# Weighted sums with the steps on partitions, and a new order before the first tile

### Which function is being tuned?

```python
def _attn_ref(q, k, v, i_gate, f_gate, o_gate):
    B, H, S, D = q.shape                      # 2, 8, 768, 40
    for t in range(S):
        kt, vt, qt = (k[:, :, t], v[:, :, t], q[:, :, t])
        m_new = np.maximum(f_gate[:, :, t] + m, i_gate[:, :, t])
        f_stab = np.exp(f_gate[:, :, t] + m - m_new)
        i_stab = np.exp(i_gate[:, :, t] - m_new)
        m = m_new
        C = f_stab[:, :, None, None] * C + i_stab[:, :, None, None] * np.einsum('bhd,bhe->bhde', vt, kt)
        n = f_stab[:, :, None] * n + i_stab[:, :, None] * kt
        h_tilde = np.einsum('bhde,bhe->bhd', C, qt)
        nq = np.einsum('bhd,bhd->bh', n, qt)[:, :, None]
        y[:, :, t] = h_tilde / np.maximum(np.abs(nq), 1.0) / (1.0 + np.exp(-o_gate[:, :, t]))

x = y.transpose(0, 2, 1, 3).reshape(1536, 320)
x = ((x @ w_a) * (x @ w_b)) @ w_out           # inner width 1536
h = x @ w_in                                  # inner width 2048
out = np.maximum(0.01 * h, h) @ w_out2
```

### What was edited?

The weighted sums and the state's part exchange stationary and moving operands: the steps of a chunk come out on the partitions, so the copies of y to SBUF and the transposes of y are gone. The loads, the gates' preparation and the first split of weights stand in another order, and so do the gates (place 0 to places 0, 2 and 6) and the first update (place 5 to place 10). The decays of chunk 0 enter as one product with a spread row.

```diff
-GATES_AT = 0
-UPDATE0_AT = 5
+GATES_PARTS_AT = (0, 2)
+GATES_AT = 6
+UPDATE0_AT = 10
...
             def load_e(c):
-                sp.wait_ge(yt_ready, 2 * c)
-                for b in range(B):
-                    sp.dma_start(qdec[half(b)],
-                                 e_scratch[c - 1:c, H * b:H * (b + 1)].to_broadcast([D, H, L])).then_inc(eab_in, 16)
+                sp.wait_ge(y_ready, 2 * c)
+                for b, rows in enumerate((HALF, D)):
+                    sp.dma_start(qdec[half(b, rows)],
+                                 e_scratch[c - 1:c, H * b:H * (b + 1)].to_broadcast([rows, H, L])).then_inc(eab_in, 16)
...
             sp.dma_start(gates0[:], gates0_d).then_inc(gates0_in, 16)
-            sp.dma_start(gates_row[0:BH], gates_d.rearrange("g c h t -> h g c t")).then_inc(gates_in, 16)
             sp.dma_start(ogate[:], o_d[:, 0]).then_inc(o_in, 16)
+            load_qk(0)
             load_w1(0)
             load_v(0)
+            load_w1(1)
+            load_w1(2)
             sp.dma_start(gates_ch[0:LBH].rearrange("p (g t) -> p g t", t=L),
                          gates_d.rearrange("g c h t -> (c h) g t")).then_inc(gates_ch_in, 16)
-            load_w1(1)
             load_k(0)
...
-            load_w1(2)
             load_w1(3)
...
-            pool.wait_ge(pre0, 6)
-            nc.gpsimd.memset(qdec[32:HALF], 0.0).then_inc(gaps_cleared, 1)
-            pool.wait_ge(gaps_cleared, 1)
+            pool.wait_ge(pre, 1)
...
-            w1_low(0)
-            w1_low(1)
-            pool.wait_ge(pre, 7)
-            w1_low(2)
+            for j in range(6):
+                w1_low(j)
             k_decayed(0)
-            for j in range(3, 9):
+            for j in range(6, 9):
                 w1_low(j)
...
-            act.dma_start(qk[:, 0], qk_d[0]).then_inc(qk_in[0], 16)
+            act.dma_start(gates_row[0:BH], gates_d.rearrange("g c h t -> h g c t")).then_inc(gates_in, 16)
...
-            yt_copy(0, 0)
-            yt_copy(0, 1)
+            nc.scalar.activation(wst0[0:BH], w_row0[0:BH], ACT.Identity,
+                                 bias=a_cum0[0:BH, L - 1:L]).then_inc(pre0, 1)
             w1_high(1)
-            for b in range(B):
-                x0_high(0, slice(b * L, (b + 1) * L), 2 * b)
+            x0_high(0, slice(0, L), 0)
             w1_high(2)
-            act.wait_ge(pre, 4)
-            nc.scalar.activation(ea[0:LBH], a_cum[0:LBH], ACT.Exp).then_inc(ea_done, 1)
-            w1_high(3)
+            x0_high(0, slice(L, CT), 2)
...
                 copy_product(t)
+                if t.n + 3 < NT1:
+                    w1_high(t.n + 3)
                 hidden_high(t)
...
-                if t.n + 4 < NT1:
-                    w1_high(t.n + 4)
...
+            dve.wait_ge(consts_r, 6)
+            nc.vector.tensor_tensor(a_of_head[:].rearrange("p (h t) -> p h t", t=L),
+                                    a_cum0[:].unsqueeze(1).to_broadcast([P, HU, L]),
+                                    head_of[:].unsqueeze(2).to_broadcast([P, HU, L]), ALU.mult).then_inc(a_spread, 1)
...
-                for x in range(HU):
+                for h in range(H):
                     for b in range(B):
-                        for odd in range(2):
-                            h = 2 * x + odd
-                            nc.tensor.matmul(banks[half(odd, DV), yt_bank(c, b), x * L:(x + 1) * L],
-                                             state[half(b), c % 2, h], qdec[half(b), h], start=(x == 0), stop=False,
-                                             skip_group_check=True)
+                        nc.tensor.matmul(y_tile(c, b)[:, h, 0:DV], qdec[half(b), h], state[half(b), c % 2, h],
+                                         start=(h == 0), stop=False, skip_group_check=True)
...
-                for x in range(HU):
-                    for odd in range(2):
-                        h = 2 * x + odd
-                        ins = nc.tensor.matmul(banks[half(odd, DV), yt_bank(c, b), x * L:(x + 1) * L],
-                                               v_tok()[:, H * b + h], wexp[:, c % 2, H * b + h],
-                                               start=(c == 0 and x == 0), stop=(x == HU - 1), skip_group_check=True)
-                ins.then_inc(yt_ready, 1)
-
-            def transpose_y(c, b):
-                pe.wait_ge(yt_copied, 2 * c + b + 1)
-                for x in range(HU):
-                    ins = nc.tensor.transpose(banks[:, y_bank(c, b), x * L:x * L + TWOV],
-                                              yt[0:TWOV, b, x * L:(x + 1) * L], ident[0:TWOV, 0:TWOV])
+                for h in range(H):
+                    ins = nc.tensor.matmul(y_tile(c, b)[:, h, 0:DV], wexp[:, c % 2, H * b + h], v_tok()[:, H * b + h],
+                                           start=(c == 0 and h == 0), stop=(h == H - 1), skip_group_check=True)
                 ins.then_inc(y_ready, 1)
...
-            for x in range(HU):
-                for n in range(4):
-                    rows = slice(QUAD * n, QUAD * (n + 1))
-                    h = QUAD * n + quarter(n).start + x
-                    nc.tensor.matmul(banks[:, quarter(n).start // HU, x * L:(x + 1) * L],
-                                     ident[rows, h:h + 1].to_broadcast([QUAD, P]), a_cum0[rows], start=False,
-                                     stop=False)
...
+            pe.wait_ge(a_spread, 1)
+            for n in QUARTERS0:
+                rows = slice(QUAD * n, QUAD * (n + 1))
+                nc.tensor.matmul(banks[:, quarter(n).start // HU, :], ones[rows], a_of_head[rows], start=False,
                                  stop=True).then_inc(abc_ready, 1)
             scores(0, 0)
             scores(0, 1)
             weighted_sum(0, 0)
             weighted_sum(0, 1)
-            transpose_y(0, 0)
-            transpose_y(0, 1)
```

More of the change, by code:

```diff
@@ L40 @@
 TWO = HALF + D
-TWOV = HALF + DV
 HU = H // 2
@@ L148, in build @@
         head_of = below("head_of_row", HU)
+        a_of_head = below("a_cum_of_head", HU * L)
         under_xs.close()
@@ L167, in build @@
         ogate = sb(att, "o_gate", [P, B, H, D])
-        yt = sb(att, "y_transposed", [P, 2, HU * L])
         state = sb(att, "state", [P, 2, H, DV])
@@ L204, in build @@
         consts_r = sem("consts_r")
-        gaps_cleared = sem("gaps_cleared")
         sel_done = sem("sel_done")
         ones_set = sem("ones_set")
+        a_spread = sem("a_spread")
+        m_copied = sem("m_copied")
         pre0 = sem("pre0")
@@ L225, in build @@
         c_ready = sem("c_ready")
-        yt_ready = sem("yt_ready")
-        yt_copied = sem("yt_copied")
         y_ready = sem("y_ready")
@@ L256, in build, with y_bank @@
         GB = 7
+        GATES = 5
         def s_bank(c, j, b):
             return (4, 7)[b] if c == 0 and j == 1 else 5 + b
-        def yt_bank(c, b):
+        def y_bank(c, b):
             return b if c == 0 else (7, 5)[b]
-        def y_bank(c, b):
-            return 2 + b if c == 0 else 6 + b
         def quarter(n):
@@ L368, in load_a @@
                 if c >= 2:
-                    sp.wait_ge(yt_ready, 2 * (c - 1))
+                    sp.wait_ge(y_ready, 2 * (c - 1))
                 sp.dma_start(wexp[:, c % 2], a_scratch[c - 1:c].to_broadcast([P, BH, L])).then_inc(abc_in[c % 2], 16)
             def load_e(c):
-                sp.wait_ge(yt_ready, 2 * c)
-                for b in range(B):
-                    sp.dma_start(qdec[half(b)],
-                                 e_scratch[c - 1:c, H * b:H * (b + 1)].to_broadcast([D, H, L])).then_inc(eab_in, 16)
+                sp.wait_ge(y_ready, 2 * c)
+                for b, rows in enumerate((HALF, D)):
+                    sp.dma_start(qdec[half(b, rows)],
+                                 e_scratch[c - 1:c, H * b:H * (b + 1)].to_broadcast([rows, H, L])).then_inc(eab_in, 16)
             def load_v(c):
@@ L422, in _ @@
             sp.wait_ge(e_out, 16)
-            sp.wait_ge(gaps_cleared, 1)
             load_e(1)
@@ L548, in o_gate @@
                 ins.then_inc(o_done, 1)
[L550 to L555, removed]
             def x0_high(c, cols, n):
@@ L578, in _, with gates @@
                                      ACT.Exp).then_inc(exp_done, 1)
-            yt_copy(0, 0)
-            yt_copy(0, 1)
+            nc.scalar.activation(wst0[0:BH], w_row0[0:BH], ACT.Identity,
+                                 bias=a_cum0[0:BH, L - 1:L]).then_inc(pre0, 1)
             w1_high(1)
-            for b in range(B):
-                x0_high(0, slice(b * L, (b + 1) * L), 2 * b)
+            x0_high(0, slice(0, L), 0)
             w1_high(2)
-            act.wait_ge(pre, 4)
-            nc.scalar.activation(ea[0:LBH], a_cum[0:LBH], ACT.Exp).then_inc(ea_done, 1)
-            w1_high(3)
+            x0_high(0, slice(L, CT), 2)
+            def gates(part):
+                if part == 0:
+                    act.wait_ge(m_in, 16 * LATER)
+                    act.wait_ge(xs_ready, 2)
```

(73 more changed lines are left out.)

### What did one profiled run look like?

How to read it: one execution, slowest core, us unless ns; L and a number is a source line. 1 busy time by engine, 2 the same in 40 slices (tenths; PEclk the granted TensorE clock), 3 DMA queues, 4 the chain that set the end, 5 groups by cost and what they waited for, 6 DMA issues and landing times.

```text
span 441.8 us, 7473 instructions
## 1 busy us (share of the span) xinstructions
PE 431.6 (98%) x2981; PEld 380.9 (86%) x2981; DVE 199.1 (45%) x355; ACT 171.9 (39%) x349; POOL 106.5 (24%) x88
## 2 busy tenths in 40 slices
PE   6889999999999999999999999999999999999997
PEld 4879999999987888888888888999999999999996
DVE  4652485847357445533322226433344333433342
ACT  3466846272463252223222225333333333333332
POOL 3369945150130030029544440000000000000000
PEclk9999999999999999999999999999999999999999
DMA  8869361443400300042122200000010000010001
GB/s 294 334 237 362 145 237 76 180 135 136 176 1 1 119 3 1 1 152 78 56 70 71 67 33 0 1 0 1 1 61 0 1 0 1 1 60 0 1 1 61
DMA packets 11224, 34.89 MB, mean 79 GB/s; under 512 B 1269, under 2 KB 3493, under 8 KB 9781
## 3 DMA queue, kind: packets, MB, share of 16 engines
q1 hardware_dynamic: 11044, 33.35, 21.1%
q10 hardware_dynamic: 144, 1.05, 0.6%
HBM read 32.31 MB, written 2.05 MB: 78 GB/s over the span
## 4 chain that ended last, share of the span: by engine, by line
PE 96%; DVE 1%; DMA 1%; ACT 1%; issue 0%; DVEq 0%; ACTq 0%
PE banks L1030 50%; PE banks L1068 19%; PE banks L1054 16%; PE banks L894 3%; PE banks L932 3%; PE banks L922 1%; DMA gate_rows<-gates 1%; PE banks L940 1%; PE banks L950 1%; PE banks L908 1%; PE banks L958 1%; ACT w_slots L569 0%; PE banks L973 0%; PE banks L980 0%; DVE weights L672 0%
## 5 line engine op out<-in xcount | busy, mean ns | idle before, releaser
L1030 PE MATMUL banks<-x_parts,w_slots 128*128 128x512 f32 (+1 forms) x984 | 197.1, 350 | 1.7 <-ACT a_copy L598 1.7
L1030 PEld LDWEIGHTS banks<-x_parts,w_slots 128*128 128x128 f32 x984 | 158.8, 189 | 25.1 <-issue 2.2
L598 ACT ACTIVATE a_copy<-banks 128x512 f32<-128x512 f32 (+1 forms) x96 | 52.1, 542 | 132.1 <-PE banks L1030 131.9
L605 ACT ACTIVATE hidden_high<-banks 128x512 fp32r<-128x512 f32 (+1 forms) x96 | 52.3, 545 | 106.3 <-DVE banks L809 66.5
L818 DVE TENSOR_TENSOR hidden_low<-banks,hidden_high 128x512 fp32r<-128x512 f32 (+1 forms) x96 | 60.0, 625 | 58.7 <-ACT hidden_high L605 56.4
L809 DVE TENSOR_TENSOR banks<-banks,a_copy 128x256 f32<-128x256 f32 (+1 forms) x48 | 27.1, 565 | 90.2 <-PE banks L1030 75.5
L811 DVE SCALAR_TENSOR_TENSOR banks<-banks,a_copy 128x512 f32<-128x512 f32 x48 | 33.6, 700 | 69.8 <-ACT a_copy L598 69.8
L1054 PE MATMUL banks<-hidden_high,w_slots 128*128 128x256 f32 (+1 forms) x240 | 64.8, 344 | 0.0
L1068 PE MATMUL banks<-w_slots,hidden_high 128*128 128x320 f32 x216 | 47.8, 308 | 0.0
L1054 PE MATMUL banks<-hidden_low,w_slots 128*128 128x256 f32 (+1 forms) x144 | 47.4, 336 | 0.0
L1054 PEld LDWEIGHTS banks<-hidden_high,w_slots 128*128 128x128 f32 x240 | 41.3, 190 | 5.6 <-issue 0.6
(11 more groups left out here) (108 smaller groups left out, 343.6 us busy)
## 6 DMA issues: line engine op xcount, KB each, us to landing
w_raw<-w SPq DMA_DIRECT2D x12, 576.0 KB, 7.5
qk_buf<-qk SPq DMA_DIRECT2D x5, 1024.0 KB, 6.5
weights<-a_scratch SPq DMA_DIRECT2D x5, 1024.0 KB, 7.0
w_raw<-w SPq DMA_DIRECT2D x9, 352.0 KB, 2.8
w_raw_extra<-w SPq DMA_DIRECT2D x7, 352.0 KB, 5.4
tok_buf<-tok SPq DMA_DIRECT2D x6, 336.0 KB, 4.7
o_gate<-og SPq DMA_DIRECT2D x6, 320.0 KB, 3.4
tok_buf<-tok SPq DMA_DIRECT2D x6, 320.0 KB, 3.9
```

The lines of the kernel that those rows point to most:

```text
L598: act.activation(acp[:, 0:t.size], banks[:, t.bank if t.layer else 0, 0:t.size], ACT.Identity).then_inc(copy_done, 1)
L605: act.activation(hh[:, t.n % 3, 0:t.size], banks[:, t.bank, 0:t.size], ACT.Identity).then_inc(high_done, 1)
L1030: ins = nc.tensor.matmul(banks[:, bank, 0:t.size], w, xs[:, xi, t.cols], start=(n == 0), stop=(n == len(terms) - 1))
```

### What were the times without the change?

| | before |
|---|---|
| median of three runs | 443.51 us |
| profiled execution, its own time | 443.48 us |
| its span | 441.8 us |
| TensorE matmul busy | 431.6 us (98%) |
| VectorE, ScalarE, GpSimd busy | 199.1, 171.9, 106.5 us |
| TensorE's share of the chain that ended last | 96% |
| TensorE's idle time, 0 to 22 us | 4.87 us |
| TensorE's idle time, 22 to 30 us | 2.03 us |
| TensorE's idle time, 30 to 400 us | 0.03 us |
| first matmul of the first tile | 21.85 us |
| mean granted clock of TensorE | 1.00 |

### Did it help?

The edit cost 6.9% of the run time.

The changed kernel takes 473.34 us (470.83 to 477.61, four runs) against 443.44 us: 6.9% slower, ratio 1.0688 with a 95% interval of 1.0620 to 1.0756. That is 29.9 us more. The profiled execution is the slowest of the four, 477.61 us with a span of 475.9 us; before it was 443.48 us with a span of 441.8 us.

What follows compares the result with a forecast made beforehand. TensorE was taken to bound the kernel almost throughout (98% busy); 443.5 + 9.7 for the sums - 1.5 kept at the start = 451.7 us. The prediction was 451.5 us, range 443.8 to 455.0.

Steps and rivals of the forecast that it cites:

- the loads set the pace: Weighted sums and state's part: a wide f32 stationary load takes 0.113 us per instruction, and fewer moving columns will not shorten it.
- the price of the sums: Per chunk: weighted sum 3.5 us against 1.88, state's part 2.0 against 1.02, transposes' 0.65 gone; net +1.9, five chunks +9.7.
- go straight into the time: TensorE after the start: 98% busy, 96% of the chain of waits, so whatever the change adds there lengthens the time.
- The start: Before 29 us: earlier gates (2 us), y copies and transposes off the chain (0.5), idle gone (2.0); up to 4.5, 1.5 kept.
- lost again to block 8 of the weights: Around tile 7: block 8, behind chunk 1's tokens, makes TensorE wait until about where that tile began before; most gain lost.
- The way to the other side: Whole kernel: wide loads hide, sums cost as before, transposes' 3.2 us go, start's 4.5 hold; about 436 us, chance 0.14 faster.

### Why the prediction named the right side and missed the size

**The main cause of the 29.9 us** is the exchange of stationary and moving operands in the sums. Made alone in the kernel before, it costs 26.2 us (469.83 against 443.63 us); the new order alone costs 3.6 us (447.22 us); together that is 29.8. Of the 26.2 us, 16.2 go when each instruction of the weighted sums moves 126 columns instead of 42 behind the same loads (453.58 us; a probe, since its sums also take in the values of neighbouring heads), and with them goes the fall of the granted clock: means of 0.956 to 0.967 with 42 columns, 0.996 to 1.000 with 126. So 16.2 us are the clock, and the 10.0 us that are left are the wide loads at full clock, less the transposes that went.

**That the loads set the pace** held, with its size. The prediction read from the kernel before that a 128-column f32 stationary takes 0.113 us per instruction, whatever moves behind it, and put the sums at 3.5 and 2.0 us a chunk, net +1.9 us with two transposes of y gone, five times: +9.7. At full clock the weighted sum took 3.59 us and the state's part 1.91 us (1.88 and 1.02 before), so with the two transposes gone (0.65 us) a chunk costs 3.59 + 1.91 - 2.90 - 0.65 = 1.95 us more. Over the five chunks the profiled execution with 126 columns took 10.1 us more than the one before; the +10.0 of the medians comes as close to 9.7 partly by luck, since it also holds chunk 0, which gave 1.3 us back in that execution. The Trainium skill has it, under "LDWEIGHTS (loading the stationary operand)" in "TensorE: Matmul & The Clock Gate", that the load's time follows the number of stationary columns. In the weighted sums this case's traces agree, with 0.112 us for 128 columns whether 42 or 126 columns moved (3.59 us a chunk at a clock of 1.00 either way). The state's part does not follow it as simply: its 128-column stationaries on 40 rows, for the two batches in different halves of the rows, came every 0.060 us (1.91 / 32), and no run separates why.

**The step that failed** is the price of the sums, 32 x 0.11 us a chunk: it took TensorE's speed as given, because the granted clock had been 1.00 throughout before, and put nothing for the clock. What the change added to TensorE did go straight into the time, as the prediction said, but a term was missing from the sum, 16.2 us. In chunk 1 of the kernel with the exchange alone, the weighted sum took 5.43 us at a mean clock of 0.65, where the kernel with 126 columns took 3.59 at 1.00, and the next tile's first product 3.31 us (64.77 - 61.46) at 0.55 instead of 2.00 (60.15 - 58.15). That is 3.15 us. Between the profiled executions of these two kernels the five chunks make 16.6 us of this, 3.1 to 4.0 each, and the start 1.5, since the first tile began at 22.23 instead of 20.79 us; that is 18.1 in all, where the medians differ by 16.2. The Trainium skill has it, in "TensorE: Matmul & The Clock Gate" under "What's actually happening", that a clock gate is set by how busy TensorE has recently been. Here the clock fell while TensorE's records, whose ends are modelled, show no gap (5.10 us busy of 5.10 in chunk 1 of the changed kernel), so by this trace it is not idle time between instructions alone that lowers it. Whether the state's part, also narrow and run just ahead at a clock of 1.00, helps to bring the fall about was not separated.

**The start** was predicted as 4.5 us gained and 3 lost again to block 8 of the weights, net -1.5. The path was right and the size of the loss was wrong: +3.6. With the order alone the first tile did begin 2.35 us earlier, and the scores ahead of tile 7 stood 3.75 us earlier, near the 4.5. But block 8 waits in the load queue behind the tokens, the tokens wait for the first state update, and that update had moved from tile 2 to tile 5; the block reached ScalarE at 44.97 us instead of 39.68. TensorE paused 7.0 us, and tile 7 began at 49.15 us where the prediction had it at about the old 45.82. Behind the pause the clock was at 0.50, and the first product of tile 7 took 3.75 us instead of 2.2. So some 8.6 us were lost instead of 3, in the slowest of the four runs. Issuing block 8 ahead of the tokens in the changed kernel gave 4.1 us back (469.20 us), a figure within a scatter of 3.4 to 6.8 us; a pause of 1.7 us was left for block 8, and block 9, which still waited there, cost one of 2.1, in place of the one of 6.3.

**The way to the other side**, wide loads hidden behind other work, did not come about: the loads were never hidden, not even behind 126 columns.

### What carries over to other kernels?

Before exchanging stationary and moving operands, price an instruction of the new shape from rows with the same stationary: here 128 f32 columns on 128 rows cost 0.11 us, whether 42, 126 or 128 columns moved. When few columns move behind such a load, look at the granted clock in the stretch and in the tile behind it: here TensorE, busy with loads by its records, fell to half its clock (1.2 GHz), and the work after it paid as well. When a step is moved to a later place, follow the load queue behind it: every load that stands after a wait on that step moves with it, needed or not.

### What did the runs show that was not expected?

More arithmetic was faster. With 126 moving columns instead of 42 in the weighted sums, the kernel with the exchange alone took 453.58 us instead of 469.83, and the clock tells the two apart: 1.00 against 0.65 as the mean over the weighted sum of chunk 1, and 1.00 against 0.55 over the first product behind it.

The fall did not always come at the same point. With block 8 moved ahead, the weighted sum of chunk 2 ran at full clock to its end (3.59 us with 42 columns), and the clock was 0.51 over the 3.51 us behind it; in chunk 1 of the changed kernel it fell within the sum.

The times of the changed kernel scattered more. Its four runs span 6.8 us (470.83 to 477.61) with mean clocks of 0.946 to 0.959, the lowest clock in the slowest run; the seven runs of the kernel before span 2.5 us. The fall of the clock alone does not explain that: the kernel with the exchange alone spans only 2.2 us at 0.956 to 0.967.
